# Four more unsplit attention units at the start, and first-MLP tiles taken in the order in which their tokens become whole

### Which function is being tuned?

```python
# attention, batch 4, heads 8, sequence 576, head size 64, all float32
scores = q @ k.T / sqrt(64)
bias = -(cum[:, :, :, None] - cum[:, :, None, :])       # cum = cumsum(max(s, 0))
scores = where(causal, -1e9, scores + minimum(bias, 0))
attn = exp(scores - max); attn = attn / (sum(attn) + 1e-9)
x = (attn @ v) as [2304 tokens, 512]
# first MLP, d_ff 1024
h = x @ w_in
solu = h * softmax(h)
ln = (solu - mean) / sqrt(var + 1e-6) * g_ln
x = ln @ w_out
# second MLP, d_ff 2048
h = x @ w_in2
out = (h * clip(h + 3, 0, 6) / 6) @ w_out2
```

### What does the change do?

The units get an explicit order of phases: first units of batch 0, then first units of batch 2 (the third batch), second units of batch 0, then first and second units of batch 1, second units of batch 2, first and second units of batch 3. The eight units at the front are all plain; the four new ones have q and k buffers behind w_out_lo and use the pair buffers of v again. The first-MLP tiles are taken in the order TOKEN_TILES; STARTS, the parts of a tile and the steps of the w_out splits are set anew.

```diff
-FIRST_KIND = [u % (2 * PAIRS) < PAIRS for u in range(UNITS)]
+FIRST, SECOND = True, False
+PHASES = ((0, FIRST), (2, FIRST), (0, SECOND), (1, FIRST), (1, SECOND), (2, SECOND), (3, FIRST), (3, SECOND))
+BATCH_OF = [PHASES[u // PAIRS][0] for u in range(UNITS)]
+FIRST_KIND = [PHASES[u // PAIRS][1] for u in range(UNITS)]
...
-H_PARTS = ((0, 9, 9), (9, 13, 16), (16, 20, 24))
-PJ_PARTS = ((0, 3, 12), (12, 24, 24), (0, 14, 24))
-
-STARTS = [14, 25, 33, 39, 45, 54, 60, 66, 72, 78, 84, 90, 96, 103, 110, 116, 122, 128, 135]
+H_PARTS = ((0, 9, 9), (9, 14, 16), (16, 20, 24))
+PJ_PARTS = ((0, 5, 13), (13, 24, 24), (0, 13, 24))
+
+TOKEN_TILES = (0, 1, 9, 10, 2, 3, 4, 5, 6, 7, 8, 11, 12, 13, 14, 15, 16, 17)
+STARTS = [13, 19, 26, 34, 41, 49, 57, 63, 71, 77, 83, 89, 97, 103, 110, 116, 122, 128, 134]
...
+QK_LOAD = 5
-W_OUT_AT = [13, 14, 19, 22, 25, 29, 32, 33]
+W_OUT_AT = [12, 15, 16, 18, 20, 21, 26, 28]
...
-PLAIN = PAIRS
+PLAIN = 2 * PAIRS
...
 def plain_values(u):
 
-    return u // 2, u % 2 * 2
+    return u // 2 % 2, u % 2 * 2
...
+def columns_of(t):
+
+    return slice(P * TOKEN_TILES[t], P * (TOKEN_TILES[t] + 1))
...
+        with ExitStack() as own:
+            qk_plain += [sb(own, f"qk_plain{u}", [P, 2 * CUT + CUT]) for u in range(PAIRS, PLAIN)]
...
             def load_pair(u):
                 p, at = plain_values(u)
+                if u >= PAIRS:
+                    sp.wait_ge(pv_done, 2 * (u - PAIRS) + 2)
                 sp.dma_start(v_pair[p][:, at:at + 2, :, :], v_pairs[u][:, 0:2]).then_inc(v_pair_loaded[u], 16)
...
             load_w_in(1)
-            load_qk(PLAIN, 0)
             load_plain(3)
             load_pair(2)
             load_w_in(2)
-            load_qk(PLAIN, 1)
             load_pair(3)
+            load_plain(4)
+            load_w_in(3)
+            load_plain(5)
             sp.wait_ge(cum_done, 1)
             sp.dma_start(cum_dram, cum[:, :]).then_inc(cum_stored, 16)
-            load_w_in(3)
+            load_plain(6)
+            load_plain(7)
             sp.wait_ge(cum_stored, 16)
-            load_qk(PLAIN + 1, 0)
...
+                for u in range(PAIRS, PLAIN):
+                    if n == BASE[u - PAIRS + 1] + 2:
+                        load_pair(u)
+                if 0 <= n - QK_LOAD < 3:
+                    load_qk(PLAIN + (n - QK_LOAD) // 2, (n - QK_LOAD) % 2)
                 if n == W_OUT_LOAD:
 
-                    sp.wait_ge(scores_ready, PLAIN_ITEMS)
+                    sp.wait_ge(scores_ready, BASE[PAIRS])
...
-                dve.tensor_copy(xT[:, d, PJW * g:PJW * (g + 1)], projected(q)).then_inc(x2_done, 1)
+                a, b = TOKEN_TILES[2 * g:2 * g + 2]
+                cols = xT[:, d, P * a:P * (b + 1)].rearrange("p (k w) -> p k w", w=P)[:, 0:b - a + 1:b - a, :]
+                dve.tensor_copy(cols, projected(q).rearrange("p (k w) -> p k w", w=P)).then_inc(x2_done, 1)
```

More of the change, by code:

```diff
@@ L124, in user_before @@
 def user_before(u):
-    if not FIRST_KIND[u] or u % (2 * PAIRS) == 0:
+    if not FIRST_KIND[u] or not FIRST_KIND[u - 1]:
         return u - 1
@@ L208 @@
         else:
-            _n = BASE[_u] - (4 if _u % (2 * PAIRS) <= PAIRS else 5)
+            _n = BASE[_u] - (4 if FIRST_KIND[_u] or FIRST_KIND[_u - 1] else 5)
         SPLIT_AT.setdefault(_n, []).append((_u, _e))
@@ L228, in units_before, with phase_of, pairs_before @@
 def units_before(t):
-    b, q = divmod(P * t + P - 1, SEQ)
-    return 2 * PAIRS * b + (PAIRS if q < CUT else 2 * PAIRS)
+    def phase_of(token):
+        return PHASES.index((token // SEQ, FIRST if token % SEQ < CUT else SECOND))
+    at = P * TOKEN_TILES[t]
+    return PAIRS * (1 + max(phase_of(at), phase_of(at + P // 2 - 1), phase_of(at + P // 2), phase_of(at + P - 1)))
+def columns_of(t):
+    return slice(P * TOKEN_TILES[t], P * (TOKEN_TILES[t] + 1))
+def pairs_before(tiles):
+    return 1 + max(TOKEN_TILES.index(i) // 2 for i in tiles)
 def whole_at(t):
@@ L323, in build @@
         with ExitStack() as own:
-            qk_plain = [sb(own, f"qk_plain{u}", [P, 2 * CUT + CUT]) for u in range(PLAIN)]
+            qk_plain = [sb(own, f"qk_plain{u}", [P, 2 * CUT + CUT]) for u in range(PAIRS)]
         w_out_hi = sb(first, "w_out_hi", [P, NF1, DM], F32R)
@@ L534, in head_of @@
         def head_of(u, e):
-            b, p = u // (2 * PAIRS), u % PAIRS
-            return HEADS * b + 2 * p + e
+            return HEADS * BATCH_OF[u] + 2 * (u % PAIRS) + e
         def w_in_part(tensor, i):
@@ L546, in tokens @@
         def tokens(u):
-            b, p, c = u // (2 * PAIRS), u % PAIRS, kind(u)
+            b, p, c = BATCH_OF[u], u % PAIRS, kind(u)
             return p, slice(SEQ * b + Q0[c], SEQ * b + Q1[c])
@@ L766, in split_x @@
                 pool.wait_ge(xs_hi_done, t + 1)
-                pool.tensor_tensor(xs_lo[:, :, :], xT[:, :, t * P:(t + 1) * P], xs_hi[:, :, :].bitcast(F32),
+                pool.tensor_tensor(xs_lo[:, :, :], xT[:, :, columns_of(t)], xs_hi[:, :, :].bitcast(F32),
                                    ALU.subtract).then_inc(xs_lo_done, 1)
@@ L1215, in split_x @@
                 wait(dve, h_ready, t)
-                dve.tensor_copy(xs_hi[:, :, :], xT[:, :, t * P:(t + 1) * P]).then_inc(xs_hi_done, 1)
+                dve.tensor_copy(xs_hi[:, :, :], xT[:, :, columns_of(t)]).then_inc(xs_hi_done, 1)
             def max1(t):
@@ L1359, in copy_probs @@
                 if FIRST_KIND[u]:
[L1360 to L1364, removed]
+                    if not FIRST_KIND[u - 1]:
+                        sc.wait_ge(pv_done, 2 * (u - 1) + 1)
+                    elif not FIRST_KIND[u - 2]:
+                        sc.wait_ge(pv_done, 2 * (u - 2) + 2)
                     else:
                         sc.wait_ge(pv_done, 2 * (u - 2) + k + 1)
-                elif k == 0 and u % (2 * PAIRS) == PAIRS:
+                elif k == 0 and FIRST_KIND[u - 1]:
                     sc.wait_ge(pv_done, 2 * (u - 2) + 2)
@@ L1423, in split_x2 @@
                 if c_ == 0:
-                    sc.wait_ge(x2_done, min(NC * (-(-GW * (g + 1) // PJW)), NPJ))
+                    sc.wait_ge(x2_done, NC * pairs_before(range(GT * g, GT * (g + 1))))
                     wait(sc, h2_ready, NF2 * (g - 1))
@@ L1519 @@
     values = values.reshape(NH, NQ, P, DH).transpose(0, 2, 1, 3)
-    plain = np.zeros((PAIRS, 2, DH, 3, CUT), np.float32)
+    plain = np.zeros((PLAIN, 2, DH, 3, CUT), np.float32)
+    plain_heads = [HEADS * BATCH_OF[u] + 2 * (u % PAIRS) for u in range(PLAIN)]
     for e in range(2):
-        plain[:, e, :, e] = qT[e:HEADS:2, :, :CUT]
-        plain[:, e, :, 2] = kT[e:HEADS:2, :, :CUT]
+        plain[:, e, :, e] = qT[[h + e for h in plain_heads], :, :CUT]
+        plain[:, e, :, 2] = kT[[h + e for h in plain_heads], :, :CUT]
     first = np.concatenate([qT[:, :, :CUT], kT[:, :, :CUT]], axis=2)
@@ L1536 @@
         "qk1": twice(second),
-        "plain": plain.reshape(PAIRS, P, 3 * CUT),
+        "plain": plain.reshape(PLAIN, P, 3 * CUT),
         "v_rows": values,
-        "v_pairs": values[:HEADS].reshape(PAIRS, 2, P, NQ, DH).transpose(0, 2, 3, 1, 4),
+        "v_pairs": np.stack([values[h:h + 2] for h in plain_heads]).transpose(0, 2, 3, 1, 4),
         "s": s.reshape(NH, SEQ),
```

### Where does the old version spend its time?

One profiled execution on the slowest core, in us unless ns is written; L12 is line 12 of the kernel. 1 busy time (PEld: TensorE's weight loads), 2 busy tenths in 40 slices (PEclk: granted clock), 3 DMA queues, 4 the chain that ended last, 5 costly groups with the idle time before them and its releaser, 6 DMA issues.

```text
span 851.5 us, 13617 instructions
## 1 busy us (share of the span) xinstructions
PE 815.1 (96%) x4804; PEld 736.3 (86%) x4804; DVE 436.6 (51%) x1060; ACT 404.5 (48%) x889; POOL 331.3 (39%) x436
## 2 busy tenths in 40 slices
PE   7778799999999999999999999999999999999998
PEld 6667689898999989889799999999999999999996
DVE  6777787678777787765542222322322222222222
ACT  5767866677766776652322533222222222222222
POOL 5877886489665886621753520000000000000000
PEclk9999799999999999999999999999999999999999
DMA  7765544344433433404031301001000001000000
GB/s 265 218 182 163 149 122 131 91 145 134 134 112 92 136 122 111 129 9 149 1 99 46 103 1 38 1 1 38 0 1 38 1 1 38 1 0 23 15 1 37
DMA packets 42162, 65.52 MB, mean 77 GB/s; under 512 B 4912, under 2 KB 23856, under 8 KB 42096
## 3 DMA queue, kind: packets, MB, share of 16 engines
q1 hardware_dynamic: 42096, 64.66, 24.5%
HBM read 59.85 MB, written 4.79 MB: 76 GB/s over the span
## 4 chain that ended last, share of the span: by engine, by line
PE 83%; DVE 6%; ACT 5%; POOL 3%; issue 3%; DMA 0%; SPq 0%; DVEq 0%; POOLq 0%; ACTq 0%
PE psum L954 10%; PE psum L994 9%; PE psum L1018 8%; PE psum L1016 8%; PE psum L1017 8%; PE psum L1034 8%; PE psum L1035 8%; PE psum L1033 8%; PE psum L921 5%; PE psum L888 4%; PE psum L871 2%; PE psum L872 2%; PE psum L973 2%; ACT prob L1352 2%; ACT p_hi L1375 1%
## 5 line engine op out<-in xcount | busy, mean ns | idle before, releaser
L1304 DVE SCALAR_TENSOR_TENSOR act<-act,psum 128x384 f32<-128x384 f32 x96 | 53.1, 553 | 283.1 <-ACT act L1465 283.1
L1465 ACT ACTIVATE act<-psum,three 128x384 f32<-128x384 f32 x96 | 55.9, 582 | 284.9 <-PE psum L1018 284.9
L1018 PE MATMUL psum<-x_hi,w_lo 128*128 128x384 f32 x384 | 129.5, 337 | 0.0
L1016 PE MATMUL psum<-x_hi,w_hi 128*128 128x384 f32 x384 | 129.4, 337 | 0.0
L1017 PE MATMUL psum<-x_lo,w_hi 128*128 128x384 f32 x384 | 129.0, 336 | 0.0
L1035 PE MATMUL psum<-w_hi,g_lo 128*128 128x512 f32 x282 | 111.5, 396 | 0.0
L1034 PE MATMUL psum<-w_lo,g_hi 128*128 128x512 f32 x282 | 111.4, 395 | 0.0
L1033 PE MATMUL psum<-w_hi,g_hi 128*128 128x512 f32 x282 | 109.7, 389 | 0.0
L1375 ACT ACTIVATE p_hi<-psum 128x384 fp32r<-128x384 f32 (+1 forms) x120 | 58.6, 502 | 75.5 <-PE psum L888 43.2
L1352 ACT ACTIVATE prob<-prob,nmax 128x128 f32<-128x128 f32 (+4 forms) x144 | 83.5, 581 | 22.8 <-DVE nmax L1147 22.3
L1165 DVE TENSOR_TENSOR p_lo<-psum,p_hi 128x384 fp32r<-128x384 f32 (+1 forms) x120 | 67.2, 571 | 38.7 <-ACT p_hi L1375 38.3
(11 more groups left out here) (119 smaller groups left out, 1853.7 us busy)
## 6 DMA issues: line engine op xcount, KB each, us to landing
qk_raw<-qk SPq DMA_DIRECT2D x32, 480.0 KB, 3.4
bias<-cum_dram SPq DMA_DIRECT2D x88, 128.0 KB, 3.5
qk_raw<-qk SPq DMA_DIRECT2D x24, 256.0 KB, 2.7
v_raw<-v_rows SPq DMA_DIRECT2D x32, 160.0 KB, 2.5
bias_tail<-cum_dram SPq DMA_DIRECT2D x32, 144.0 KB, 3.8
w_raw<-w_in SPq DMA_DIRECT2D x16, 256.0 KB, 3.1
w_raw<-w_out SPq DMA_DIRECT2D x16, 256.0 KB, 4.1
out<-out_sb SPq DMA_DIRECT2D x5, 768.0 KB, 3.5
```

Source lines behind the costliest of these rows:

```text
L1016: pe.matmul(ps, w2_hi[f][:, cols], xh, start=(c_ == 0), stop=False)
L1018: last = pe.matmul(ps, w2_lo[f][:, cols], xh, start=False, stop=(c_ == NC - 1))
```

### How fast was the old version?

| what | before |
|---|---|
| median time of the runs | 854.55 us |
| time of the profiled execution | 853.66 us |
| its span in the trace | 851.5 us |
| TensorE busy (PE) | 815.1 us, 96% |
| VectorE busy (DVE) | 436.6 us, 51% |
| ScalarE busy (ACT) | 404.5 us, 48% |
| GpSimd busy (POOL) | 331.3 us, 39% |
| moved by DMA | 65.52 MB |

### What was predicted before the run?

No single engine was taken to bound 20 to 110 us, TensorE 110 to 440 us; -22 us late, +16 us early, 3 to 5 us filled, +3 us w_out wait: about -6 us, so 848.5 us (840 to 857 us).

### What happened to the run time?

The kernel now needs 0.52% less time.

The changed kernel took 850.68 us, the median of six runs (850.08 to 852.46), against 855.2 us for the kernel before beside it (854.15 to 857.37). The ratio is 0.9948, with a 95% interval of 0.9934 to 0.9961: faster by half a per cent.

The account below looks back on a forecast made before the run.

Parts of the forecast that it names:

- The claim that the start has slack on no engine but in the sum of them: From 20 to 110 us no single engine is the limit; some 17 us of TensorE time stand empty.
- GpSimd and ScalarE have no room later for the moved units' splits: Full stage: the four moved units need no splits at the start, work GpSimd and ScalarE can't fit later; no size given.
- The dearer unsplit form: TensorE, four moved units at the start: unsplit costs 5.8 against 4.5 us a unit, 5 us more for four.
- The growing wait for w_out: Start, step 12: it comes earlier with the same bytes ahead of w_out, so its wait may grow about 3 us.
- The exchange of 22 us late for 16 us early: TensorE: 4 x 4.5 us and about 4 us of transposes leave the full stage; eight start items add 16 us.
- The net: Whole kernel: all terms together give about -6 us, 848.5 us expected; chances 0.70 faster, 0.20 slower.
- the filling: 20 to 110 us: two more tiles at hand and sooner first-MLP tiles fill 3 to 5 of 17 empty us.

### Why was the prediction right, and where its sum was not?

**The main cause.** The changed kernel is faster because TensorE is better filled in the first 120 us. There it is busy 102.8 us after and 97.9 us before, 4.9 us more, and its clock is 0.96 against 0.93 (before, then after):

```profile
0.00:120.00 120.00, 97.88 (x583) 83.00 (x584) 90.70 (x254) 86.36 (x213) 92.53 (x131) 0.93 0.62 187
```

```profile
0.00:120.00 120.00, 102.80 (x631) 89.42 (x632) 86.58 (x251) 79.07 (x198) 67.87 (x95) 0.96 0.52 168
```

Behind that stretch the two kernels are alike or the changed one is slightly worse: from 120 to 440 us it is busy 308.5 us against 309.9. Over the whole span idle time fell by 4.1 us and busy time rose by 1.1 us, which is the 3.0 us between the profiled spans; the medians are 4.5 us apart (850.7 against 855.2 us).

**What fills it.** Three parts of the change were each put back by themselves, and without any one of them, the rest left as it was, the kernel is slower than with no change at all (855.8 us and 856.0 us beside these runs):

- The four moved units split instead of unsplit: 862.7 us. Between 20 and 40 us TensorE is then 14.35 us busy rather than 18.67, with GpSimd at 17.64 us rather than 13.64 and a wait of 3.93 us for q and k in the chain.
- The two tiles that those units make whole taken later, with the steps that this forces: 870.7 us. This kernel also packs the other tiles, so the number is no price of the tiles alone.
- The old steps of the tiles: 865.9 us, and 860.9 us with the parts of a tile and the w_out splits old as well.

These losses are 10 to 20 us above the changed kernel's 850.7, against a gain of 4.5, so they can't be added up into shares of the gain. In the versions that were tried the parts hold only together. My reading is that the order brings tiles early, the early steps use them, and the unsplit form keeps the helper engines and the transfers from blocking both. No version with a part put back was searched for its own best steps. So it is shown that each part is needed with these steps, and not shown that it is needed with any. Moving the tiles up in the kernel before, without the moved units, took 876.5 us: the tile's input waited behind the splits of first units on GpSimd (0.72 + 0.72 + 0.68 + 0.23 + 1.01 us for one head in that trace), and TensorE stood 5.1 us, the largest of several waits.

**The claim that the start has slack on no engine but in the sum of them: right.** The prediction took 17 us of empty TensorE time between 20 and 110 us and said that 3 to 5 us of them would be filled. Measured: 90 - 77.9 = 12.1 us stay empty, so 5.2 us were filled. The mechanism (two more tiles at hand, tiles started sooner, no splits) is what the runs bear out. One premise is off: the prediction said that GpSimd and ScalarE have no room later for the moved units' splits. From 110 to 440 us they were busy 222.6 and 207.0 of 330 us before, and GpSimd's relief of 25.3 us lies wholly ahead of 110 us. That is where the old order ran the split first units of the second batch; the change lets them run later.

**The dearer unsplit form: right in a unit, wrong in the balance.** It was put at 5.8 against 4.5 us a unit, 5 us more for four. All forms of plain scores and value products went from 23.3 to 46.6 us, exactly 5.8 us for each of four more units. But the split first units fell from 58.3 to 36.3 us, 22.0 us rather than 4 x 4.5 = 18. The missing 4 us are the second batch's first units, which the old order ran in part at a reduced clock (0.50 from 95 to 105 us) and the new one runs later, at a clock of 1.00. Before, from 75 to 112 us, and after, from 100 to 140 us, one of their score forms (xcount, busy us, mean ns):

```profile
L871 PE MATMUL psum<-qk_hi 128*128 128x128 f32 x8 | 2.6, 327 | 0.0
```

```profile
L898 PE MATMUL psum<-qk_hi 128*128 128x128 f32 x8 | 2.0, 254 | 0.0
```

So of the 5 us only 1.3 were left in the busy time of these forms. The prediction had taken the price at full clock and had not asked which work stood in the slow stretch.

**The growing wait for w_out: wrong.** The prediction added 3 us for it, since step 12 comes earlier in time. In the changed kernel no w_out transfer is in the chain, and a wait of 3.98 us was there before. The transfer did not stay where it was while the step moved up: the first load of w_out was issued at 29.5 us rather than 35.9, and its split began at 36.4 us rather than 39.9. Nor was that wait worth anything: the kernel before with only its first w_out splits moved behind the landing took 855.9 us, a ratio of 0.9998 (0.9985 to 1.0011). With the wait gone the chain goes through VectorE, ScalarE and TensorE instead. GpSimd, which I had named as the bound beside it, was busy for 18.9 of the 20 us from 20 to 40 us but is no piece of that chain from 20 to 110 us; which limit took the wait's place is open. A piece of the chain is what ended last, not what the time would fall by.

**The exchange of 22 us late for 16 us early: the term that was mis-sized.** The sum took 4 x 4.5 us and 4 us of transposes out of the late stage and put 16 us back at the start, 2 us for each of eight items, since the plain items of before were said to run from about 5 to 20 us. Those are the starts of their score matmuls (4.7 to 19.9 us); the last of their products with v starts at 28.0 us. In the changed kernel the last scores start at 40.8 us and the last products at 52.2 us, 21 and 24 us later. By the prediction's own price the four units are 4 x 5.8 us and the same 4 us of transposes, 27 us and not 16. The exchange saved nothing: over the whole span TensorE's busy time rose by 1.1 us.

**The net: the filling was forecast well, the size of the sum and in part its side came out by luck.** -22 + 16 - 4 + 3 is -7, which the prediction called about -6; -4.5 us was measured, -3.0 between the spans. In the spans the exchange is +1.1 rather than -6, the filling -4.1 where 3 to 5 us were expected, and the w_out wait 0 rather than +3. An error of 7 us on one side met one of 3 us on the other. With 27 us for the moved units the sum would have been +4, slower; that it came out faster is owed to the w_out wait, which did not grow (3 us), and to the 4 us that the second batch's first units got back with the clock, which the prediction had not seen.

**What stays empty.** TensorE's waits for the low parts of the probabilities are 8.3 us in all from 0 to 150 us, the longest 3.3 us; they were 3.6 us before. The windows of the changed kernel show the largest hole:

```profile
70.00:75.00 5.00, 4.00 (x27) 3.10 (x25) 4.94 (x12) 3.64 (x9) 3.86 (x5) 1.00 0.46 151
75.00:80.00 5.00, 1.61 (x9) 1.33 (x10) 4.54 (x14) 4.54 (x9) 4.76 (x7) 0.93 0.70 216
80.00:85.00 5.00, 4.15 (x17) 3.46 (x16) 1.50 (x4) 1.36 (x4) 2.57 (x4) 0.50 0.23 59
```

and its chain through them, on VectorE alone from 70 to 79 us:

```profile
70.05 0.71 DVE w_out_lo L1236
70.76 0.47 DVE prob L1174
71.23 1.14 DVE nmax L1248
...
77.17 1.30 DVE es L1257 x2
...
78.57 0.69 DVE p_lo L1192
...
79.39 1.31 PE psum L915 x5
```

From 70 to 80 us VectorE works 9.48 of 10 us, on a w_out split, row maxima, a tile's maximum and softmax product among others; the low part of the probabilities comes behind them, TensorE is 1.61 of 5 us busy from 75 to 80 us, and then runs at 0.50.

### What carries over to other kernels?

Where one engine is the limit late and none is early, look for work that can be moved to the start in a form that is cheap for the engines short of room there, even if it costs the limiting engine more: here 1.1 us more of busy time was repaid by 4.1 us less of idle time. Price the moved work by the same rows on both sides of the sum, and not by how long it seemed to take where other work ran beside it. Change the order of the work and the steps that interleave it together, and judge them together: the new order on the old steps was 5 to 10 us slower than no change, and the old order on denser steps 21 us. And do not take a wait on the chain as a gain before it is tried: removing one of 4 us was worth nothing (855.9 us against 856.0), and the engine that was fullest beside it, GpSimd at 94%, is not on the chain that took its place.

### What did the runs show of the hardware?

In two runs a longer idle time on TensorE cost about as much again, since the clock fell behind the gaps. With the two early tiles taken later the span grew by 22.0 us, of which 10.1 us were idle time and 11.9 us the same matmuls taking longer; with the tiles moved up in the kernel before it grew by 22.8 us, 12.5 us idle and 10.3 us longer matmuls. In the run with the early tiles taken later the granted clock stood at 0.50, the 1.2 GHz level, in the windows after TensorE had been busy 1.96 and 2.44 of 5 us. It was back at 1.00 behind one window with 4.15 of 5 us busy, and at 0.71 behind another with 4.16. The Trainium skill, "TensorE: Matmul & The Clock Gate", section "HAM oscillation — how this bites in real kernels", describes such a return to half rate after a gap, in a kernel that waits for transfers. The traces here agree with the halving, and show it with waits for VectorE (the changed kernel, 75 to 85 us) and for GpSimd (tiles moved up in the kernel before, 105 to 115 us) instead of a transfer.
